# Attention: who rounds q and k, who copies the row factors, who adds the constant to the row sums

### What is the reference?

```python
# q, k, v: (4, 8, 576, 64), f: (4, 8, 576)
scores = scale * np.matmul(q, k.transpose(0, 1, 3, 2))
cum = np.cumsum(np.log(np.clip(f, 0.0001, 1.0)), axis=-1)
decay = cum[:, :, :, None] - cum[:, :, None, :]
scores = np.where(causal, -1000000000.0, scores + decay)
scores = scores - np.max(scores, axis=-1, keepdims=True)
attn = np.exp(scores)
attn = attn / (np.sum(attn, axis=-1, keepdims=True) + 1e-09)
attn_out = np.matmul(attn, v)
# then two feed-forward layers on 2304 tokens of 512:
# an RMS norm, x @ w_gate, silu(g) * (x @ w_val), @ w_out;  and silu(h @ w_in) @ w_out
```

### What was edited?

ScalarE, not VectorE, rounds q and k of the next pair, right behind its copy of the turn "rest"; VectorE copies both halves of the row factors and adds the constant to the row sums just before it inverts them. ScalarE's two operations for these are gone. The semaphore `rows_out` takes over the counting of the row factors' copies.

```diff
--- before.py
+++ after.py
@@ -59,7 +59,11 @@
     for _e, _back in ORDER:
         if 0 <= _p - _back < NPAIRS:
             TURN[_p - _back, _e] = len(TURN)
-LAST_TURN = len(TURN)
+
+
+def copies(turn):
+
+    return sum(1 for key, at in TURN.items() if at <= turn and key[1] != "rows")
 
 
 def tiles_of(entry):
@@ -354,6 +358,7 @@
         early_step = sem("early_step")
         half_mean_done = sem("half_mean_done")
         half_mean_out = sem("half_mean_out")
+        rows_out = sem("rows_out")
         out_act = sem("out_act")
         out_dve = sem("out_dve")
         pv_done = sem("pv_done")
@@ -982,11 +987,6 @@
                 nc.scalar.activation(tile, tile, ACT.Exp, bias=row_min[:, s:s + 1], scale=-1.0,
                                      accum_out=row_sum[:, p % 2, s:s + 1]).then_inc(exped, 1)
 
-            def row_sums(p):
-
-                act.wait_ge(exped, TILES * (p + 1))
-                nc.scalar.activation(row_sum[:, p % 2, :], row_sum[:, p % 2, :], ACT.Copy, bias=DEN_EPS).then_inc(summed, 1)
-
             def take_out(p, entry):
 
                 if p == 0:
@@ -996,12 +996,11 @@
                 from_bank, to = turn_view(entry, 0)
                 nc.scalar.activation(to, from_bank, ACT.Copy).then_inc(out_act, 1)
 
-            def row_scales(p):
-
-                act.wait_ge(transposed, TURN[p, "rows"] + 1)
-                wait(act, x_done, 2 * p)
-                from_bank, to = rows_view(0)
-                nc.scalar.activation(to, from_bank, ACT.Copy).then_inc(out_act, 1)
+            def qk_round(p):
+
+                act.wait_ge(qk_in, 48 * (p - 1))
+                wait(act, scored, TILES * (p - 1))
+                nc.scalar.activation(qk_hi[:, p % 2, :], qk_raw[:, :], ACT.Copy).then_inc(qk_hi_done, 1)
 
             def guess_log(span):
 
@@ -1118,6 +1117,8 @@
                 if p > 0:
                     take_out(p - 1, 3)
                     take_out(p - 1, "rest")
+                if 0 < p < NPAIRS - 1:
+                    qk_round(p + 1)
                 if here:
                     exps(p, 4)
                     exps(p, 5)
@@ -1126,18 +1127,14 @@
                     exps(p, 6)
                 if p == NPAIRS:
                     xb_high(0, "B22")
-                if p > 0:
-                    row_scales(p - 1)
                 if p == NPAIRS - 1:
                     xb_high(0, "B21")
                     exps(p, 7)
                     take_out(p, "first")
                     exps(p, 8)
-                    row_sums(p)
                 elif here:
                     exps(p, 7)
                     exps(p, 8)
-                    row_sums(p)
                     take_out(p, "first")
                 if p == GUESS_PAIR + 1:
                     guess_exp(0)
@@ -1287,12 +1284,6 @@
             nc.vector.tensor_tensor_scan(sums[:, EARLY[1]], log_f[:, EARLY[1]], zeros[:, EARLY[1]], sums[:, QA - 1:QA],
                                          ALU.add, ALU.add).then_inc(scanned, 1)
 
-            def qk_round(p):
-
-                dve.wait_ge(qk_in, 48 * (p - 1))
-                wait(dve, scored, TILES * (p - 1))
-                nc.vector.tensor_copy(qk_hi[:, p % 2, :], qk_raw[:, :]).then_inc(qk_hi_done, 1)
-
             def shift(p, s):
 
 
@@ -1341,10 +1332,13 @@
 
                 dve.wait_ge(transposed, TURN[p, "rows"] + 1)
                 wait(dve, x_done, 2 * p)
-                from_bank, to = rows_view(1)
-                nc.vector.tensor_copy(to, from_bank).then_inc(out_dve, 1)
+                for b in range(2):
+                    from_bank, to = rows_view(b)
+                    nc.vector.tensor_copy(to, from_bank).then_inc(rows_out, 1)
 
             def invert(p):
+                dve.wait_ge(exped, TILES * (p + 1))
+                nc.vector.tensor_scalar(row_sum[:, p % 2, :], row_sum[:, p % 2, :], DEN_EPS, None, ALU.add).then_inc(summed, 1)
                 dve.wait_ge(summed, p + 1)
                 nc.vector.reciprocal(row_sum[:, p % 2, :], row_sum[:, p % 2, :]).then_inc(inverted, 1)
 
@@ -1352,10 +1346,7 @@
 
                 q0, nq = ((0, QA), (QA, QB))[part]
                 dve.wait_ge(pv_done, 2 * p + part + 1)
-                if part == 0:
-                    dve.wait_ge(out_act, TURN[p, "rows"] + 1)
-                else:
-                    dve.wait_ge(out_dve, TURN[p, "rows"] + 1)
+                dve.wait_ge(rows_out, 2 * p + part + 1)
                 at = (p // DC) * SEQ + q0
                 nc.vector.tensor_tensor(x_sb[:, p % DC, at:at + nq], banks[:, 6 + part, 0:nq], row_scale[:, q0:q0 + nq],
                                         ALU.mult).then_inc(x_done, 1)
@@ -1495,8 +1486,6 @@
                     take_out(p - 1, "rest")
                 if p in MEAN_PAIRS:
                     take_first_mean(MEAN_PAIRS.index(p), 0)
-                if 0 < p < NPAIRS - 1:
-                    qk_round(p + 1)
                 if here:
                     shift(p, 6)
                     shift(p, 7)
@@ -1779,8 +1768,12 @@
 
             def taken(turn):
 
-                pe.wait_ge(out_act, turn + 1)
-                pe.wait_ge(out_dve, turn + 1)
+                pe.wait_ge(out_act, copies(turn))
+                pe.wait_ge(out_dve, copies(turn))
+
+            def rows_taken(p):
+
+                pe.wait_ge(rows_out, 2 * (p + 1))
 
             def turn(p, entry):
 
@@ -1797,7 +1790,7 @@
                 elif p == 0:
                     pe.wait_ge(cum_taken, 4)
                 else:
-                    taken(TURN[p - 1, "rows"])
+                    rows_taken(p - 1)
                 for k, (s, j) in enumerate(tiles):
                     for b in range(2):
                         rows = slice(HP * b, HP * (b + 1))
@@ -2047,7 +2040,7 @@
                     if plain(n):
                         for c in PLAIN_ORDER:
                             if n == 0 and c == 3:
-                                taken(LAST_TURN - 1)
+                                rows_taken(NPAIRS - 1)
                             if n == 0 and c == 1:
                                 pe.wait_ge(x_done, 2 * NPAIRS)
                             if c == 3 and n == MEAN_CYCLE[1]:
```

### What did one profiled run look like?

One profiled execution on the slowest core, in us unless ns is written; L12 is line 12 of the kernel. 1 busy time (PEld: TensorE's weight loads), 2 busy tenths in 40 slices (PEclk: granted clock), 3 DMA queues, 4 the chain that ended last, 5 costly groups with the idle time before them and its releaser, 6 DMA issues.

```text
span 964.0 us, 17030 instructions
## 1 busy us (share of the span) xinstructions
PE 950.2 (99%) x6207; PEld 879.2 (91%) x6207; DVE 641.9 (67%) x1243; ACT 443.5 (46%) x972; POOL 340.1 (35%) x310
## 2 busy tenths in 40 slices
PE   8999999999999999999999999999999999999998
PEld 5777777999999999999999999989899898898996
DVE  7898996888677796887862896606837068370541
ACT  7877887444344243442342452515516145162441
POOL 6789685216014534243342352121211302112022
PEclk9999999999999999999999999999999999999999
DMA  7767775687357567567576675450464505634212
GB/s 201 238 195 205 202 216 182 229 315 272 122 199 307 202 253 282 201 245 278 209 282 230 251 250 198 183 210 23 186 251 175 195 25 196 262 149 161 84 43 89
DMA packets 74146, 192.72 MB, mean 200 GB/s; under 512 B 8464, under 2 KB 38928, under 8 KB 67920
## 3 DMA queue, kind: packets, MB, share of 16 engines
q1 hardware_dynamic: 74064, 191.64, 56.2%
HBM read 150.12 MB, written 41.49 MB: 199 GB/s over the span
## 4 chain that ended last, share of the span: by engine, by line
PE 84%; DVE 1%; issue 0%; ACT 0%; DVEq 0%
PE banks L1896 21%; PE banks L1898 21%; PE banks L1897 21%; PE banks L2029 7%; PE banks L2028 7%; PE banks L2027 7%; PE banks L1837 1%; PE banks L1745 0%; PE banks L1804 0%; DVE probs L1319 0%; DVE scratch L1593 0%; PE banks L1817 0%; DVE pta L1331 0%; PE banks L2003 0%; PE banks L2004 0%
## 5 line engine op out<-in xcount | busy, mean ns | idle before, releaser
L1896 PE MATMUL banks<-xb,wu 128*128 128x384 f32 x864 | 289.0, 334 | 0.0
L1898 PE MATMUL banks<-xb,wu 128*128 128x384 f32 x864 | 288.7, 334 | 0.0
L1897 PE MATMUL banks<-xb,wu 128*128 128x384 f32 x864 | 288.6, 334 | 0.0
L854 POOL TENSOR_TENSOR wd<-stage_d,wd 128x512 fp32r<-128x512 f32 x84 | 118.9, 1422 | 469.5 <-ACT wd L1080 469.5
L1896 PEld LDWEIGHTS banks<-xb,wu 128*128 128x128 f32 x864 | 162.2, 188 | 0.4
L1897 PEld LDWEIGHTS banks<-xb,wu 128*128 128x128 f32 x864 | 162.2, 188 | 0.2
L1898 PEld LDWEIGHTS banks<-xb,wu 128*128 128x128 f32 x864 | 162.2, 188 | 0.0
L1166 ACT ACTIVATE scratch<-scratch 128x384 f32<-128x384 f32 x144 | 75.3, 523 | 112.9 <-DVE scratch L1551 51.1
L1175 ACT ACTIVATE hid_main<-scratch 128x384 fp32r<-128x384 f32 x144 | 72.2, 517 | 117.8 <-DVE scratch L1593 117.8
L1080 ACT ACTIVATE wd<-stage_d 128x512 fp32r<-128x512 f32 x84 | 51.6, 630 | 141.7 <-PE banks L2029 100.3
L1600 DVE TENSOR_TENSOR hid_main<-scratch,hid_main 128x384 fp32r<-128x384 f32 x144 | 88.2, 627 | 40.6 <-ACT hid_main L1175 36.3
(11 more groups left out here) (188 smaller groups left out, 1651.3 us busy)
## 6 DMA issues: line engine op xcount, KB each, us to landing
wu<-kept SPq DMA_DIRECT2D x48, 1792.0 KB, 9.9
stage_d<-w SPq DMA_DIRECT2D x84, 256.0 KB, 2.9
kept<-ws SPq DMA_DIRECT2D x14, 1024.0 KB, 5.2
kept<-wu SPq DMA_DIRECT2D x12, 768.0 KB, 4.1
qk_raw<-qk_t SPq DMA_DIRECT2D x14, 576.0 KB, 3.5
cum_b<-cum_dram SPq DMA_DIRECT2D x30, 256.0 KB, 4.5
kept<-xb SPq DMA_DIRECT2D x6, 1024.0 KB, 5.2
kept<-ws SPq DMA_DIRECT2D x8, 768.0 KB, 6.5
```

Of the source, the lines that this page charges most:

```text
L854: nc.gpsimd.tensor_tensor(wd[:, d % 2, 1, :], stage_d[:, d % 2, :], f32(wd[:, d % 2, 0, :]), ALU.subtract).then_inc(wd_split, 1)
L1896: nc.tensor.matmul(dst, w_hi_part, m_hi, start=start, stop=False)
L1897: nc.tensor.matmul(dst, w_hi_part, m_lo, start=False, stop=False)
L1898: return nc.tensor.matmul(dst, w_lo_part, m_hi, start=False, stop=stop)
```

### What were the times without the change?

| | before |
|---|---|
| median of 3 runs | 966.22 us |
| profiled execution | 965.67 us, span 964.0 us |
| TensorE matmul busy | 950.2 us (99%) |
| VectorE busy | 641.9 us (67%) |
| ScalarE busy | 443.5 us (46%) |
| GpSimd busy | 340.1 us (35%) |

### What was expected?

It took VectorE's sequence and TensorE's path as nearly tied in attention; +2.7 us for the addition, 0.5 to 1.5 for the later split, less 1 to 2 won back, summed to about +2.3 us: 968.5 us, range 963 to 973.

### Faster or slower?

New time over old: 1.0054, so slower.

The changed kernel takes 971.86 us (median of 8 runs, 969.40 to 974.02) against 966.09 us (8 runs) for the kernel before: the ratio is 1.0054, 95% interval 1.0043 to 1.0066. The profiled execution took 971.72 us, its span is 970.0 us.

The account below looks back on a forecast made before the run.

Parts of the forecast that it names:

- The direction: Whole kernel: slower, 968.5 us; chances 0.42 slower by over 0.3%, 0.36 within 0.3%, 0.22 faster by over 0.3%.
- the main cause: Between second and third score tiles, VectorE's 9-column addition lengthens the path TensorE waits on: about 0.2 us, 13 times, +2.7 us.
- The relief of VectorE: Late in each pair of heads, VectorE loses about 0.4 us net; most becomes a longer wait for TensorE's values.
- won back in pairs where VectorE is behind: In attention pairs where VectorE is behind, its lighter load wins back perhaps 1 to 2 us.
- The later split of q and k: High part ready perhaps 0.2 us later from ScalarE, so GpSimd's subtraction delays the next scores: 0.5 to 1.5 us.
- The strongest way to the other side: In most pairs VectorE's sequence, not TensorE's, sets the period: 0.4 us times 13 off, 961 us; no separate chance given.

### Why was the prediction right about the sign and short on the size?

The prediction said slower, 968.5 us, in a range of 963 to 973; the kernel takes 971.86 us. The direction and the main cause held, and the sum came out at 2.3 us where 5.8 were measured. The range was wide: it would also have held a kernel 3 us faster than before. What failed is where the time was looked for. The prediction added its cost up over the thirteen steady pairs and put nothing at either end of attention, nothing for the row factors on VectorE and nothing for the clock. In the profiled executions the steady pairs lost 1.3 us, the first pair 3.2 us and the last two 1.6 us.

The parts in the profiled executions, one of each kernel (us; those with a * began pair 0 about 0.5 us later):

| | first period | pairs 1 to 13 | last two periods |
|---|---|---|---|
| before | 10.6 | 113.1 | 18.8 |
| changed | 13.8 | 114.5 | 20.4 |
| rounding alone moved | 12.7 | 111.8 | 19.1 |
| row factors alone moved * | 9.8 | 112.8 | 19.9 |
| addition alone moved * | 10.4 | 115.4 | 20.7 |
| changed, addition back on ScalarE * | 9.9 | 111.3 | 20.0 |
| changed, no addition | 11.8 | 112.8 | 20.4 |
| changed, addition twice | 14.0 | 117.3 | 21.1 |

**The main cause.** The addition of the constant to the row sums, 9 columns, costs about 3.5 us on VectorE, where it cost nothing on ScalarE. With it left out of the changed kernel the time was 968.3 us, with it given back to ScalarE 968.4 us, with it done twice 975.2 us. It sits between the second and the third score tile, where TensorE waits for row minima. These waits of TensorE's weight loads were 5.4 us without the addition and 9.2 us with it. The prediction had this, with 0.2 us a pair and 2.7 us in all. The period of the pairs that nothing else held up was 8.85 us with no addition, 9.16 with one and 9.36 with two, so the first costs 0.3 us and the next 0.2. The addition's own slot is 0.21 us; in nearly every pair the third tile starts 0.22 us after the start of the inversion when an addition stands ahead of it and 0.12 us without (66.75 to 66.98 and 64.01 to 64.14 are two such pairs). Why the inversion overlaps less with an addition ahead of it was not settled. This term was right in kind and about 0.8 us too small. At the full clock, by two or three executions of each kernel, the addition costs 2.0 to 2.8 us (969.6 against 967.6 and 966.9 us), close to the 2.7.

**The relief of VectorE pays in the steady pairs and not in the time.** The prediction said that most of the 0.4 us a pair taken off VectorE fall where it waits for TensorE's values anyway, and credited 1 to 2 us won back in pairs where VectorE is behind. Both parts showed. VectorE's idle time behind TensorE's values is 10.6 us, against 2.9 us in the kernel before. And pairs 1 to 13 took 1.4 us less with the rounding moved alone, 1.8 us less with everything moved but the addition. With the rounding moved alone the time was 967.2 us all the same, ratio 1.0008 (0.9996 to 1.0020): in its profiled execution the first period was 2.1 us longer, and the clock was at 0.999 or more in only 2 of 11 runs, against 19 of 29 before.

**The later split of q and k.** The prediction charged 0.5 to 1.5 us for it. The rounding took 1.27 us on ScalarE, as estimated (1.3), but TensorE's waits for the split fell, its weight loads' from 3.0 to 1.4 us. They also fell, to 1.0 us, with the rounding moved alone, where nothing had been added in front of them, and stood at 3.1 us in the changed kernel without the addition. So they vary by about as much as the charge, and this cost did not show.

**What the prediction did not have: the granted clock.** The mean granted clock was 0.996 in 5 of 8 runs, and those took about 2.9 us more than the two at full clock (972.5 against 969.6 us). In the profiled execution it stood at 0.50 from 18 to 22 us, behind a stretch in which TensorE was busy 1.04 of 2 us. With 18 short matmuls on constants in that gap the changed kernel took 970.3 us, 1.6 us less (the intervals of the two ratios overlap), and the clock stayed up in 4 of 5 runs. The cause of the gap in the first pair is in part late data, which differs from run to run, and in part the addition, which took 0.66 us there. The addition is not alone in making the fall frequent: with it back on ScalarE or left out the clock was at 0.999 or more in 3 of 12 runs each, and with the rounding alone on ScalarE in 2 of 11. What in the rounding's new place does it was not followed up. The prediction read the clock of the kernel before as given, and did not ask how near to a fall it was.

**What the prediction did not have: VectorE and GpSimd hold each other up.** Copying the row factors on VectorE cost 1.8 us alone (967.9 us), which the prediction set at nothing. In that profile, of an execution only 0.7 us slower than the kernel before's, the steady pairs were no longer than before; the last one was 1.1 us longer, beside an operation of 0.61 us that took 1.73 us while a GpSimd operation ran. In the changed kernel it took 1.39 us. All fourteen profiled executions agree: where this operation took 1.4 to 2.0 us, in nine, the last two periods took 19.9 to 21.1 us, and where it took 0.61 us, in five, 18.8 to 19.1 us. That the one causes the other was not tested by taking the GpSimd operation away.

**The parts do not add up.** Alone, the addition costs 6.8 us, the row factors 1.8 and the rounding 1.1, in all 9.7; together they cost 5.8. With the rounding still on VectorE, the addition hits an engine with less room. That is argued, not shown by a run. Each of the three sums also holds its own share of lowered clock.

**The strongest way to the other side**, that VectorE's own sequence sets the period, would have given 961 us. It falls: with the rounding alone off VectorE, 1.0 us a pair, no pair became shorter than the 8.85 us that the kernel before already had, and pairs 1 to 13 gave back 1.4 us of 12. VectorE's sequence set the period of a few pairs, not of most.

**A wrong turn behind the prediction.** That the place of the addition alone explains its cost was my next theory. Addition and inversion put behind the fourth score tile left the time at 972.0 us. The undisturbed pairs fell to 8.88 us, but the load, rounding and split of q and k, and the spread factors, were late in the others. With two buffers for q and k as well it took 968.8 us. The two buffers without the later place were run only in the kernel before, where they gave about 1 us (965.1 us).

### What carries over to other kernels?

Work is not equal by its length: 0.2 us inside the stretch for which TensorE waits costs more than a copy of 1.3 us that sits in a slack engine, so move things by the place of their wait and not by an engine's busy share. When a tuned loop has several paths nearly tied, moving one operation hands the limit to the next path: look for what takes over, and try the moves together as well as alone. Read a profile's ends as well as its steady part: here most of the loss in the profiled execution lay in the first and the last pairs. Watch TensorE's gaps at the start of a kernel: runs of the changed kernel whose clock fell took 2.9 us more than those at the full clock, and a few matmuls on constants in the gap kept the clock up in 16 of 18 runs of three kernels.

### What did the runs show of the hardware?

**VectorE operations from SBUF wait for GpSimd.** The rounding from SBUF to SBUF took 0.82 us on VectorE when GpSimd was idle and up to 2.0 us in the kernel before when it ran (once 2.8 us, in the kernel before with two buffers for q and k, the inversion later in the pair and no addition). In that kernel's pair of 1.97 us it ended 0.69 us after GpSimd's operation (69.26 + 1.97 against 69.12 + 1.42), in the kernel before's pair of 2.00 us 0.68 us after (47.99 + 2.00 against 46.93 + 2.38). The normalisation with two SBUF inputs took 0.61 us alone and 1.73 us with the row factors alone moved, where it ended 0.41 us after GpSimd's operation. The first addition, in the changed kernel, shows the same:

```profile
16.97 0.66 DVE L1341 TENSOR_SCALAR row_sum<-row_sum 128x9 f32<-128x9 f32 x1
```

```profile
15.88 1.49 POOL L812 TENSOR_SCALAR_AFFINE_SELECT cum_b<-cum_b 128x256 f32<-128x256 f32 x4 [2.18 <-DMA cum_b<-cum_dram]
```

It took 0.66 us instead of 0.17 and ended 0.26 us after GpSimd's four selects. In each case the end lies a fixed piece behind GpSimd's end, as if the operation did its work only from there: all eight roundings of the kernel before that took over 0.83 us ended 0.68 or 0.69 us behind the end of a GpSimd operation. The order of the starts matters: the normalisation that began 0.10 us ahead of GpSimd's operation kept its 0.61 us, and GpSimd's then took 2.18 us, where it took 1.82 and 1.83 us when it was first. VectorE's copies out of PSUM kept their times (0.41 to 0.49 us for the row factors in all profiles), and ScalarE's rounding kept 1.26 to 1.29 us throughout. The Trainium skill, on the page "GPSIMD Engine Reference" in the section "Specifications", says that GpSimd's interfaces to SBUF are shared with VectorE, with contention for Vector instructions in a 2-port mode or with two SBUF inputs. The trace agrees with a normalisation of 1.73 instead of 0.61 us.

**A short rounding is not a cheap one.** On VectorE it was 0.82 us at its best and 1.01 on average over 20 to 140 us of the kernel before, and 1.35 on average in the kernel with the late inversion; on ScalarE it was 1.27 us, within 0.02. With two buffers, no addition, the extra matmuls and the late inversion, the kernel with the rounding on VectorE took 970.5 us; with the rounding on ScalarE and the inversion in its old place, 963.7 us. The two differ in both, so how much is the rounding's was not told apart.

**The clock falls in some executions of a kernel and not in others.** At 0.999 or more were 45 of 76 runs of the kernel before (7 of 18 in its worst series, 9 of 12 in its best), 2 of 8 of the changed one, 2 of 11 with the rounding alone moved, and 16 of 18 of the three kernels with the extra matmuls in the gap of the first pair. What decides it in a single run was not settled.
